# Two groups of x loaded a second time by tokens, and streamed buffers padded to 2,048 bytes

## The edit

x of groups 3 and 5 is loaded once more from `x_blocks`, an input that already holds it with tokens on partitions, into two new buffers; `turn_x` and its copies are left out for these groups and `partial_h` reads the loaded rows. The order of the loads changes and w_out2 becomes the last. The ring buffers get rows of 512 columns (2,048 bytes) of which 500 are used, and the order of the buffers in SBUF changes. Two PSUM banks of the partial sums are exchanged.

```diff
@@ -37,6 +37,10 @@
     GROUPS1 = [(b, min(b + 4, BLOCKS)) for b in range(0, BLOCKS, 4)]
     GROUPS = len(GROUPS1)
     LAST = GROUPS - 1
+
+    TURNED = (0, 1, 2, 4, 6)
+    BY_TOKENS = tuple(g for g in range(GROUPS) if g not in TURNED)
+    assert TURNED[-1] == LAST and len(BY_TOKENS) == 2
...
+        early = ExitStack()
+        x_tok_first = sb("x_tok_first", [BLOCK, 4, QUARTERS, C], fp32, early)
+        early.close()
         e_late = sb("e_late", [128, GROUPS - 2, WINDOW], fp32)
+        early = ExitStack()
+        x_tok_second = sb("x_tok_second", [BLOCK, 4, QUARTERS, C], fp32, early)
+        early.close()
         e_hi = sb("e_hi", [128, WINDOW], fp32r)
         hi_t = sb("hi_t", [128, WINDOW], fp32)
         lo_t = sb("lo_t", [128, WINDOW], fp32)
-        a_stack = sb("a_stack", [128, 2, TOK], fp32r)
+        a_stack = sb("a_stack", [128, 2, BANK], fp32r)
+
+
+        early = ExitStack()
+        x_tok = sb("x_tok", [BLOCK, 2, QUARTERS, 4, C], fp32, early)
+        probs = sb("probs", [BLOCK, 2, 4 * 128], fp32, early)
+        scores_t = sb("scores_t", [128, 2, WIDE], fp32, early)
+        early.close()
+        leaky = sb("leaky", [128, DEPTH, BANK], fp32)
+        relu_hi = sb("relu_hi", [128, DEPTH, BANK], fp32r)
+        relu_lo = sb("relu_lo", [128, DEPTH, BANK], fp32r)
+        assert 2 * QUARTERS * 4 * C + 2 * 4 * 128 + 2 * WIDE <= 3 * DEPTH * BANK
+
+        early = ExitStack()
+        w_out1_sb = sb("w_out1_sb", [128, HIDDEN], fp32, early)
+        w_in2_sb = sb("w_in2_sb", [128, HIDDEN], fp32, early)
+        w_out2_sb = sb("w_out2_sb", [128, HIDDEN], fp32, early)
+        early.close()
+        gelu = sb("gelu", [128, DEPTH, BANK], fp32)
+        gelu_hi = sb("gelu_hi", [128, DEPTH, BANK], fp32r)
+        gelu_lo = sb("gelu_lo", [128, DEPTH, BANK], fp32r)
+        assert 3 * HIDDEN == 3 * DEPTH * BANK
+        early = ExitStack()
+        w_in1_sb = sb("w_in1_sb", [128, HIDDEN], fp32, early)
+        early.close()
+        y_hi = sb("y_hi", [128, 2, BANK], fp32r)
+        y_lo = sb("y_lo", [128, 2, BANK], fp32r)
+        out_sb = sb("out_sb", [128, 2, BANK], fp32)
+
+
...
-        leaky = sb("leaky", [128, DEPTH, TOK], fp32)
-        relu_hi = sb("relu_hi", [128, DEPTH, TOK], fp32r)
-        relu_lo = sb("relu_lo", [128, DEPTH, TOK], fp32r)
-        sb("rest_of_stage1", [128, (2 * QUARTERS * 4 * C + 2 * 4 * 128 + 2 * WIDE) - 3 * DEPTH * TOK], fp32)
-
...
-        gelu = sb("gelu", [128, DEPTH, TOK], fp32)
-        gelu_hi = sb("gelu_hi", [128, DEPTH, TOK], fp32r)
-        gelu_lo = sb("gelu_lo", [128, DEPTH, TOK], fp32r)
-        sb("rest_of_weights", [128, 3 * HIDDEN - 3 * DEPTH * TOK], fp32)
...
-        HP_BANK = (6, 6, 6, 7, 7, 2, 3)
+        HP_BANK = (6, 6, 6, 7, 7, 3, 2)
...
+            def load_x_tok(g):
+                b, e = GROUPS1[g]
+                sp.dma_start(by_tokens(g)[:, :, :, :].rearrange("p b q c -> p (b q c)"),
+                             x_blocks[:, b * QUARTERS * C:e * QUARTERS * C]).then_inc(x_tok_loaded[g], 16)
+
             load_x(1)
+            load_x(2)
             sp.dma_start(w_out1_sb[:, :], w_out1).then_inc(w_out1_loaded, 16)
-            load_x(2)
+            load_x(3)
             sp.dma_start(w_in2_sb[:, :], w_in2).then_inc(w_in2_loaded, 16)
-            load_x(3)
             load_x(4)
-            sp.dma_start(w_out2_sb[:, :], w_out2).then_inc(w_out2_loaded, 16)
+            load_x_tok(BY_TOKENS[0])
             load_x(5)
             load_x(6)
+            load_x_tok(BY_TOKENS[1])
             sp.dma_start(w_in1_sb[:, :], w_in1).then_inc(w_in1_loaded, 16)
+            sp.dma_start(w_out2_sb[:, :], w_out2).then_inc(w_out2_loaded, 16)
 
...
-                k = g * QUARTERS + q
+                k = TURNED.index(g) * QUARTERS + q
...
             def partial_h(g):
                 pe.wait_ge(p1_copied, g + 1)
-                pe.wait_ge(x_even_copied, 2 * (g + 1))
-                pe.wait_ge(x_odd_copied, 2 * (g + 1))
+                if g in TURNED:
+                    pe.wait_ge(x_even_copied, 2 * (TURNED.index(g) + 1))
+                    pe.wait_ge(x_odd_copied, 2 * (TURNED.index(g) + 1))
+                else:
+                    pe.wait_ge(x_tok_loaded[g], 16)
                 if g == LAST - 1:
-                    pe.wait_ge(x_odd_copied, 2 * LAST + 1)
+                    pe.wait_ge(x_odd_copied, 2 * TURNED.index(LAST) + 1)
                 for j in range(n_blocks(g)):
                     for q in range(QUARTERS):
+                        rows = x_tok[:, TURNED.index(g) % 2, q, j, :] if g in TURNED else by_tokens(g)[:, j, q, :]
                         last = nc.tensor.matmul(ps[q * M:(q + 1) * M, HP_BANK[g], (g % 4) * C:(g % 4 + 1) * C],
                                                 probs[:, g % 2, j * 128 + q * M:j * 128 + (q + 1) * M],
-                                                x_tok[:, g % 2, q, j, :], start=(j == 0), stop=(j == n_blocks(g) - 1))
+                                                rows, start=(j == 0), stop=(j == n_blocks(g) - 1))
                 last.then_inc(hp_ready, 1)
...
-                    turn_x(g, q)
+                    if g in TURNED:
+                        turn_x(g, q)
...
             def copy_x_odd(g):
+                turn = TURNED.index(g)
                 for q in (1, 3):
-                    act.wait_ge(x_turned, g * QUARTERS + q + 1)
-                    if g >= 2:
-                        act.wait_ge(hp_ready, g - 1)
-                    k = g * QUARTERS + q
-                    nc.scalar.copy(x_tok[:, g % 2, q, 0:n_blocks(g), :].rearrange("p b c -> p (b c)"),
+                    k = turn * QUARTERS + q
+                    act.wait_ge(x_turned, k + 1)
+                    if turn >= 2:
+                        act.wait_ge(hp_ready, TURNED[turn - 2] + 1)
+                    nc.scalar.copy(x_tok[:, turn % 2, q, 0:n_blocks(g), :].rearrange("p b c -> p (b c)"),
                                    ps[0:BLOCK, X_BANK[k % len(X_BANK)], 0:n_blocks(g) * C]).then_inc(x_odd_copied, 1)
 
...
-                copy_x_odd(g)
+                if g in TURNED:
+                    copy_x_odd(g)
...
-                    copy_x_even(g, q)
+                    if g in TURNED:
+                        copy_x_even(g, q)
```

More of the change, by code:

```diff
@@ L154, in attention_moe_kernel @@
         x_quarter_loaded = [sem(f"x_quarter_loaded{q}") for q in range(QUARTERS)]
+        x_tok_loaded = {g: sem(f"x_tok_loaded{g}") for g in BY_TOKENS}
         x_loaded = {g: sem(f"x_loaded{g}") for g in range(1, GROUPS)}
@@ L192, in tokens, with by_tokens @@
             return slice(GROUPS1[g][0] * BLOCK, GROUPS1[g][1] * BLOCK)
+        def by_tokens(g):
+            return {BY_TOKENS[0]: x_tok_first, BY_TOKENS[1]: x_tok_second}[g]
         def n_tokens(g):
@@ L644, in copy_x_even @@
             def copy_x_even(g, q):
[L645 to L649, removed]
+                turn = TURNED.index(g)
+                k = turn * QUARTERS + q
+                dve.wait_ge(x_turned, k + 1)
+                if turn >= 2:
+                    dve.wait_ge(hp_ready, TURNED[turn - 2] + 1)
+                nc.vector.tensor_copy(x_tok[:, turn % 2, q, 0:n_blocks(g), :].rearrange("p b c -> p (b c)"),
                                       ps[0:BLOCK, X_BANK[k % len(X_BANK)], 0:n_blocks(g) * C]).then_inc(x_even_copied, 1)
```

## The computation

```python
def mab(q, kv):                      # C = 128, scale = 1/sqrt(C)
    s = scale * (q @ kv.T)
    a = np.exp(s - s.max(-1, keepdims=True))
    a /= a.sum(-1, keepdims=True) + 1e-09
    return a @ kv
h = mab(inducing, x)                 # x: 12480 x 128, inducing: 32 x 128
y = mab(x, h)
g = np.maximum(0.01 * (y @ w_in1), y @ w_in1);  y = g @ w_out1    # 128 -> 2048 -> 128
z = y @ w_in2;  out = (z / (1 + np.exp(-1.702 * z))) @ w_out2     # 128 -> 2048 -> 128
```

## The kernel as it stood

| | us |
|---|---|
| median of 3 runs (968.85 to 970.7) | 969.24 |
| profiled execution, its time | 969.21 |
| profiled execution, its span | 967.1 |
| TensorE (PE) busy | 956.9 (99%) |
| VectorE (DVE) busy | 747.7 (77%) |
| ScalarE (ACT) busy | 680.6 (70%) |
| GpSimd (POOL) busy | 24.8 (3%) |

### Its profile

One profiled execution on the slowest core, in us unless ns is written; L12 is line 12 of the kernel. 1 busy time (PEld: TensorE's weight loads), 2 busy tenths in 40 slices (PEclk: granted clock), 3 DMA queues, 4 the chain that ended last, 5 costly groups with the idle time before them and its releaser, 6 DMA issues.

```text
span 967.1 us, 12424 instructions
## 1 busy us (share of the span) xinstructions
PE 956.9 (99%) x4502; PEld 779.7 (81%) x4502; DVE 747.7 (77%) x1368; ACT 680.6 (70%) x1315; POOL 24.8 (3%) x43
## 2 busy tenths in 40 slices
PE   8999999999999999999999999999999999999998
PEld 6668788888788888788888788888788888888887
DVE  3679788777788777788777789777779777878764
ACT  4587686676686766686676686766686676686666
POOL 6300000000000000000000000000000000000000
PEclk9999999999999999999999999999999999999999
DMA  9200000000000000000000000000000000000000
GB/s 365 76 1 11 18 5 22 15 8 22 16 7 23 14 9 22 15 8 22 14 10 21 14 9 22 13 10 23 12 10 22 6 16 22 6 17 21 3 9 21
DMA packets 47676, 23.67 MB, mean 24 GB/s; under 512 B 43392, under 2 KB 47104, under 8 KB 47104
## 3 DMA queue, kind: packets, MB, share of 16 engines
q1 hardware_dynamic: 47184, 22.39, 8.2%
q10 hardware_dynamic: 432, 0.51, 0.2%
HBM read 10.60 MB, written 6.39 MB: 18 GB/s over the span
## 4 chain that ended last, share of the span: by engine, by line
PE 96%; ACT 2%; DVE 1%; DMA 0%; issue 0%; DVEq 0%; ACTq 0%
PE ps L507 9%; PE ps L529 9%; PE ps L508 9%; PE ps L509 9%; PE ps L530 9%; PE ps L531 9%; PE ps L462 9%; PE ps L464 9%; PE ps L481 9%; PE ps L463 9%; PE ps L342 1%; PE ps L426 1%; ACT leaky L612 1%; PE ps L352 1%; ACT relu_hi L613 1%; PE ps L373 1%
## 5 line engine op out<-in xcount | busy, mean ns | idle before, releaser
L633 ACT ACTIVATE gelu<-ps 128x500 f32<-128x500 f32 (+1 forms) x400 | 236.8, 592 | 255.1 <-PE ps L531 255.1
L815 DVE TENSOR_TENSOR gelu_lo<-gelu,gelu_hi 128x500 fp32r<-128x500 f32 (+1 forms) x400 | 270.9, 677 | 163.0 <-ACT gelu_hi L634 163.0
L804 DVE TENSOR_TENSOR relu_lo<-leaky,relu_hi 128x500 fp32r<-128x500 f32 (+1 forms) x400 | 271.2, 678 | 19.5 <-ACT relu_hi L613 6.4
L634 ACT ACTIVATE gelu_hi<-ps 128x500 fp32r<-128x500 f32 (+1 forms) x400 | 234.1, 585 | 0.0
L615 ACT ACTIVATE leaky<-ps 128x500 f32<-128x500 f32 (+1 forms) x379 | 226.1, 597 | 0.0
L802 DVE CAST relu_hi<-leaky 128x500 fp32r<-128x500 f32 (+1 forms) x379 | 155.7, 411 | 10.6 <-ACT leaky L615 10.6
L462 PE MATMUL ps<-relu_lo,w_out_hi 128*128 128x500 f32 (+1 forms) x400 | 158.2, 396 | 2.4 <-DVE relu_lo L804 2.2
L529 PE MATMUL ps<-y_lo,w_in_hi 128*128 128x500 f32 (+1 forms) x400 | 155.7, 389 | 0.1
L507 PE MATMUL ps<-gelu_lo,w_out_hi 128*128 128x500 f32 (+1 forms) x399 | 155.7, 390 | 0.0
L508 PE MATMUL ps<-gelu_hi,w_out_lo 128*128 128x500 f32 (+1 forms) x400 | 155.6, 389 | 0.0
L509 PE MATMUL ps<-gelu_hi,w_out_hi 128*128 128x500 f32 (+1 forms) x400 | 155.2, 388 | 0.0
(11 more groups left out here) (114 smaller groups left out, 595.4 us busy)
## 6 DMA issues: line engine op xcount, KB each, us to landing
x_t<-x_transposed SPq DMA_DIRECT2D x5, 960.0 KB, 14.1
a_stack<-hi_t SPq DMA_DIRECT2D x176, 15.6 KB, 1.8
a_stack<-lo_t SPq DMA_DIRECT2D x176, 15.6 KB, 1.8
w_out_sb<-w_out SPq DMA_DIRECT2D x2, 1024.0 KB, 12.3
w_in_sb<-w_in SPq DMA_DIRECT2D x2, 1024.0 KB, 13.5
out_chunks<-out_sb SPq DMA_DIRECT2D x3, 240.0 KB, 2.7
x_t<-x_transposed ACTq DMA_DIRECT2D x2, 240.0 KB, 4.3
x_t<-x_transposed SPq DMA_DIRECT2D x2, 240.0 KB, 4.0
```

The source lines that it names most:

```text
L804: nc.vector.tensor_tensor(relu_lo[:, p % DEPTH, 0:w], leaky[:, p % DEPTH, 0:w], relu_hi[:, p % DEPTH, 0:w].bitcast(fp32), ALU.subtract).th ...
L815: nc.vector.tensor_tensor(gelu_lo[:, f % DEPTH, 0:w], gelu[:, f % DEPTH, 0:w], gelu_hi[:, f % DEPTH, 0:w].bitcast(fp32), ALU.subtract).the ...
```

## Forecast, written ahead of the run

TensorE, busy without a gap from 200 us, was taken as the bound, so a gain at the start shifts everything forward: about 3.9 us removed, less a wait of up to 1.3, taken as 3.4, gives 965.8 us, range 964.3 to 968.0.

## Measured

About level: a run takes 0.49% more time than it did.

The changed kernel takes 974.51 us (median of 6 runs, 972.46 to 975.68) against 969.38 us before in the same six rounds: a ratio of 1.0049, 95% interval 1.0039 to 1.0059. It is slower by about 5 us, where 3.4 us faster was forecast.

The account below looks back on a forecast made before the run.

Parts of the forecast that it names:

- priced the new loads by their bytes: Loads at the start: 0.98 MB more at 369 GB/s after w_out2's old landing at 24.3 us puts x of group 5 at 26.9.
- a wait of at most 1.3 us: TensorE at the start: x of group 5 wanted at 25.6 us, landing at 26.9; such a wait would leave 2.6 us of gain.
- when w_out2 is wanted (after 65 us): Start: w_out2 comes last, near 36 us, is split by about 44, and is first wanted after 65 us.
- The gain of the removed transpositions: TensorE at the start: two blocks of 16 transpositions removed, about 3.9 us, all on the path; 3.4 us taken as gain.
- The padded buffers: Ring rows of 2,048 instead of 2,000 bytes: no effect expected, since old offsets already change and TensorE's steps do not differ visibly.
- The slowdown that it named as the way to a loss: Streamed matmuls: 2,048-byte stride adds 2 ns on about 4,000, 8 us, less 3.4, at 974 us; chance of slower 0.05.

## Looking back

### Why the forecast of a gain was wrong

**The main cause: the two new loads of x by tokens have 120 rows, and while they were in flight all transfers were slow.** With eight rows of padding added to each of the two loads, so that they have 128, the kernel took 965.97 instead of 974.51 us, 8.5 us less. The forecast priced the new loads by their bytes at the rate of the old ones, 369 GB/s, and had x of group 5 at 26.9 us at the latest, a wait of at most 1.3 us. That step failed. With 120 rows the bandwidth fell to 222 GB/s between 20 and 25 us with the DMA engines fully busy, x of group 5 held the scores back to 31.97 us, and TensorE waited for loads 1.77, 1.30 and 2.19 us. With 128 rows the same stretch moved 401 GB/s. The rival, the 53,248 bytes between the rows in memory, is out: with the rows laid out one behind the other, still 120, the stretch moved 210 GB/s and the kernel took 972.04 us, no clear gain.

**The second cause: GpSimd's split of w_out2 into its high and low part fell beside VectorE's work on the first chunk.** The forecast looked at when w_out2 is wanted (after 65 us) and found room. It left out what the split does to a neighbour. VectorE's product of 125x128 took 1.22 instead of 0.29 us beside it and the difference of 125x256 took 1.44 instead of 0.42, and TensorE waited 2.89 us for the result, where it had waited 0.24. With the split moved ahead (made from the copy of w_in2, so with its values) and the rest of the change kept, the kernel took 970.36 us, 4.2 us less. Part of both causes is TensorE's clock: after its waits the granted clock averaged 0.72 between 30 and 36 us and 0.62 between 50 and 54 us, some of that time being at 1.2 instead of 2.4 GHz, where before it was 2.4 GHz throughout the start. A block of scores right after the wait of 2.19 us took 1.33 us instead of 0.99.

The Trainium skill says that GpSimd shares its way into SBUF with VectorE, against VectorE's operations with two SBUF inputs or in a two-port mode (GPSIMD Engine Reference, "Specifications"). The trace agrees for the product and the difference, which have two inputs in SBUF, while three operations that read PSUM and one SBUF tensor took 2.05 us together with GpSimd busy and 2.06 before. A cast (0.58 instead of 0.29 us) and an addition of a constant to 125x4 (0.58 instead of 0.17) grew too, with one input in SBUF; in which mode they ran no run shows.

**The gain of the removed transpositions was there, but mis-sized: 1.5 us instead of 3.4.** With 128 rows in the loads, the split moved ahead and the old buffers put back the kernel took 967.67 us against 969.18 before. Taking 3.9 us of matmuls out of a full engine did not bring 3.9 us, because those matmuls had covered other waits: without them TensorE waits 0.68 us for ScalarE's copy of the turned exponentials of group 2, 0.18 for x of group 4 and 0.54 for x of group 5, and by the spread of the peaks, the small matmul behind the last scores, the gain was 2.35 us. The range had counted such a wait for x of group 5 alone (2.6 us of gain at worst). Another 0.5 us went after that (1.88 us left at the first matmul with w_in1); there GpSimd's split, as that run placed it, ran beside the scaling of the fold matrix, 0.60 us instead of 0.28.

**The padded buffers, for which the forecast expected nothing, gave about 4 us.** Alone they made the kernel before 3.8 us faster (965.25 against 969.07 us), and putting the old ones back into the kernel with 128 rows and the early split cost 4.25. The forecast had argued that the old rows lie at changing offsets and that the steps do not differ. But all steps of the old kernel ran on such rows, so their likeness said nothing of padded ones. The slowdown that it named as the way to a loss, 2 ns more for each matmul, did not come; that its figure, 974 us, is nearly the measured time is chance. This gain hid part of the loss: in the changed kernel's trace the first chunk is 8.5 us late, and the span ends 5.6 us later than before.

Step by step, the token loads gain 1.5 us, the buffers 4.25, and the two causes together lose 11.1 (974.51 against 963.42 us with 128 rows and the early split): +5.3 us, where +5.1 were measured. The three are steps of one chain from the kernel before to the changed one, so that they add up shows only that the runs agree. The shares of the two causes depend on the order. The 128 rows are worth 8.5 us with the split left late and 6.9 with it early; the early split is worth 4.2 us with 120 rows and 2.6 with 128. Where the time goes can be read from the first `gelu_hi` of ScalarE, an operation of the second layer of the first chunk:

| profiled execution | first `gelu_hi`, us | span, us |
|---|---|---|
| before | 72.48 | 967.1 |
| changed kernel | 80.98 | 972.7 |
| with 128 rows | 74.53 | 964.9 |
| with the early split | 78.38 | 968.7 |
| with both | 70.50 | 960.4 |

Up to there 128 rows bring 6.5 us, the early split 2.6, both 10.5. The other 1.4 to 1.8 us of each difference in span lie in the chunks behind, where the changed kernel's execution had one of five stretches at 35.73 us for 16 steps and each of the other three had three; whether that has to do with the causes is not shown.

### What to carry to other kernels

Price a load by its shape as well as its bytes: here 128 rows moved nearly twice the bytes per us that 120 did. Look in the trace at the time of one packet and at GB/s beside the DMA share; full engines at half the rate were here the sign of it. Before work is moved to a later place on GpSimd, look at what VectorE does there on the path that sets the end: here the operations that grew read and wrote SBUF alone. And work taken from a full engine is only worth what the waits that it covered leave over; find those waits before counting it.

Of the kernels that use the real w_out2, the one with the padded buffers alone took 965.25 us and the whole change with 128-row loads 965.97. As long as the split of w_out2 stays where it delays VectorE, the token loads bring nothing beyond the buffers.

### What the runs showed of the hardware that I had not expected

- Beside two loads of 120 rows of 8 KB the packets of all transfers took nearly twice as long (500 to 600 ns instead of 309 for 8 KB, about 150 instead of 79 for 1,920 bytes): 222 against 401 GB/s with 128 rows.
- A VectorE operation of 0.29 us took up to 1.22 us beside a GpSimd operation of 1.26 us; operations that read PSUM and one SBUF tensor were not touched.
- With rows of 2,048 bytes and the new order of the buffers a chunk of 16 steps takes 35.73 or 36.27 us, and mostly keeps to one of the two for four chunks; with rows of 2,000 bytes it takes about 36.2. The switches lie where a block of second scores is put between the steps. What chooses, and whether the pitch or the new order of the buffers makes 35.73 us possible, was not tried. How many stretches take 35.73 us differs between the traces of the kernels (one to three of five) and would explain the spread of the changed kernel's runs (3.2 us), which is argued and not shown.
